# Attention ahead of two feed-forward layers: another order of the maxima on VectorE, other queues for the first loads, and products of zeros on TensorE

## The diff under test

On VectorE the maxima of units 3 and 4 stand behind the low part of the next pair's q, with the third low part of the probabilities between them, and the two steps of the first row scale follow. The first loads of q are issued on SyncE's queue without waiting for GpSimd's zeros, those of k on ScalarE's queue, and beta's load stands behind them. TensorE multiplies zeros (the cleared `v_h`) into bank 7 of PSUM, which nothing reads before it is written again: ten products ahead of the first transposes, four behind them, and twelve in the first pair between its last scores and the transposes of phi.

```diff
--- before.py
+++ after.py
@@ -386,17 +386,21 @@
 
         @block.sync
         def _(sp):
-            sp.dma_start(beta_b[:], beta.partition_broadcast(P)).then_inc(beta_in, 16)
+            def load_tiles(buf, src, m, par):
+                for h in range(2):
+                    sp.dma_start(buf[:, par, 0:4, h, :],
+                                 src[bass.ds(2 * m + h, 1), 0:S0, :].rearrange(
+                                     "o (t p) d -> p (o t) d", p=P)).then_inc(qk_in[par], 16)
+
+            def load_last(buf, src, m, par):
+                sp.dma_start(buf[0:ST, par, 4, :, :],
+                             src[bass.ds(2 * m, 2), S0:S, :].rearrange("h p d -> p h d")
+                             ).then_inc(qk_in[par], 16)
 
             def load_qk(m, par):
                 for buf, src in ((q_in, q_d), (k_in, k_d)):
-                    for h in range(2):
-                        sp.dma_start(buf[:, par, 0:4, h, :],
-                                     src[bass.ds(2 * m + h, 1), 0:S0, :].rearrange(
-                                         "o (t p) d -> p (o t) d", p=P)).then_inc(qk_in[par], 16)
-                    sp.dma_start(buf[0:ST, par, 4, :, :],
-                                 src[bass.ds(2 * m, 2), S0:S, :].rearrange("h p d -> p h d")
-                                 ).then_inc(qk_in[par], 16)
+                    load_tiles(buf, src, m, par)
+                    load_last(buf, src, m, par)
 
             def load_vm(m, par):
                 for h in range(2):
@@ -457,8 +461,11 @@
                 for r in range(1 if n < N1 else 2):
                     store_hid(n, q, r)
 
+            load_tiles(q_in, q_d, 0, 0)
             sp.wait_ge(zeroed, 1)
-            load_qk(0, 0)
+            load_last(q_in, q_d, 0, 0)
+            load_last(k_in, k_d, 0, 0)
+            sp.dma_start(beta_b[:], beta.partition_broadcast(P)).then_inc(beta_in, 16)
             sp.dma_start(z_all[:].rearrange("p m d -> p (m d)"),
                          z_prev.rearrange("b h d -> (b h d)").partition_broadcast(P)
                          ).then_inc(z_in, 16)
@@ -652,6 +659,12 @@
                 if h == 1 and j == 4:
                     last.then_inc(o_done, 1)
 
+            def zeros(count):
+                for _ in range(count):
+                    nc.tensor.matmul(psum[:, 7 * BANK:8 * BANK], v_h[:, 0, 0, :],
+                                     v_h[:, 0:2].rearrange("p t h c -> p (t h c)"), start=True,
+                                     stop=True, skip_group_check=True)
+
             def pair(m, par, first=False, final=False):
 
                 n, old = m - 1, 1 - par
@@ -663,6 +676,8 @@
                     tr_k(m + 1, old)
                     tile_scores(m, par, 1)
                     tile_scores(m, par, 0)
+                    pe.wait_ge(maxed, 5)
+                    zeros(12)
                     tr_phi(m)
                     pe.wait_ge(maxed, UNITS)
                     prob_transposes(m, par, 0)
@@ -817,9 +832,12 @@
                                  w[:, 0], w[:, 1], f == 0, f == F2 - 1)
                 last.then_inc(f_done, 1)
 
+            pe.wait_ge(g_step, 1)
+            zeros(10)
             pe.wait_ge(masks_made, 1)
             tr_q(0, 0)
             tr_k(0, 0)
+            zeros(4)
             pair(0, 0, first=True)
             with pe.Fori(0, PAIRS // 2 - 1) as i:
                 pair(2 * i + 1, 1)
@@ -965,12 +983,12 @@
                 make_norm(m, 2)
                 if not final:
                     lo_q(m + 1, 1 - par)
+                max_unit(m, par, 3)
                 lo(3)
+                max_unit(m, par, 4)
                 row_scale(m, 0, 0)
-                max_unit(m, par, 3)
+                lo(4)
                 row_scale(m, 0, 1)
-                max_unit(m, par, 4)
-                lo(4)
                 max_unit(m, par, 5)
                 row_scale(m, 1, 0)
                 max_unit(m, par, 6)
@@ -1157,6 +1175,10 @@
         @block.scalar
         def _(act):
             act.sem_inc(x_stored, START)
+            for h in range(2):
+                act.dma_start(k_in[:, 0, 0:4, h, :],
+                              k_d[h:h + 1, 0:S0, :].rearrange("o (t p) d -> p (o t) d", p=P)
+                              ).then_inc(qk_in[0], 16)
             act.wait_ge(beta_in, 16)
             nc.scalar.activation(g_tmp[:, 0], beta_b[:], ACT.Exp, scale=-1.0).then_inc(g_exp, 1)
```

## The computation

```python
scores = scale * np.matmul(q, k.transpose(0, 1, 3, 2))
scores = np.where(causal, -1000000000.0, scores)
scores = scores - scores.max(-1, keepdims=True)
a = np.exp(scores)
a /= a.sum(-1, keepdims=True) + 1e-09
local = np.matmul(a, v)
q_p = phi(q)                       # phi(x) = where(x > 0, x, exp(x) - 1) + 1
mem_ret = np.einsum('bhsd,bhde->bhse', q_p, M_prev)
mem_norm = np.einsum('bhsd,bhd->bhs', q_p, z_prev)[..., None] + 1e-06
g = 1.0 / (1.0 + np.exp(-beta))[None, :, None, None]
attn = g * mem_ret / mem_norm + (1 - g) * local
...
g = x @ w_gate                     # x: attn as (2304, 512); d_ff 1536
x = (g * sigmoid(g) * (x @ w_val)) @ w_out
h = x @ w_in                       # d_ff 2048
out = (h * sigmoid(1.702 * h)) @ w_out2
```

## Where the time went without the edit

| what | before |
|---|---|
| time, median of 3 runs (lowest to highest) | 1067.29 us (1067.19 to 1067.44) |
| the profiled execution's own time | 1067.62 us |
| its span | 1065.8 us |
| busy: TensorE products, VectorE, ScalarE, GpSimd | 1034.5, 561.9, 571.0, 447.6 us |
| TensorE's share of the chain that ended last | 82% |
| TensorE busy from 40 to 60 us | 19.48 of 20 us |
| TensorE busy from 20 to 24 us, granted clock | 0.59 of 4 us, 0.76 |
| TensorE's granted clock from 24 to 28 us | 0.50 |

### Its profile

One profiled execution on the slowest core, in us unless ns is written; L12 is line 12 of the kernel. 1 busy time (PEld: TensorE's weight loads), 2 busy tenths in 40 slices (PEclk: granted clock), 3 DMA queues, 4 the chain that ended last, 5 costly groups with the idle time before them and its releaser, 6 DMA issues.

```text
span 1065.8 us, 18710 instructions
## 1 busy us (share of the span) xinstructions
PE 1034.5 (97%) x6136; PEld 966.1 (91%) x6136; DVE 561.9 (53%) x1233; ACT 571.0 (54%) x1280; POOL 447.6 (42%) x434
## 2 busy tenths in 40 slices
PE   4999999999999999999999999999999999999998
PEld 3888888888999999999999999999999988888886
DVE  6888888888975454444653434355233242222221
ACT  4788888897665353443633333376555753233332
POOL 6778778898584141351633301164422750000000
PEclk9999999999899999999999999999999999999999
DMA  7222322320112312124343333124543554344442
GB/s 170 60 53 62 69 49 54 69 47 1 56 53 99 129 61 92 47 90 162 116 144 99 111 105 97 52 104 136 181 158 135 164 191 143 98 126 126 127 127 66
DMA packets 128051, 107.33 MB, mean 101 GB/s; under 512 B 66672, under 2 KB 121968, under 8 KB 127856
## 3 DMA queue, kind: packets, MB, share of 16 engines
q1 hardware_dynamic: 125392, 101.75, 31.6%
q10 hardware_dynamic: 2592, 4.72, 1.3%
HBM read 68.69 MB, written 37.75 MB: 100 GB/s over the span
## 4 chain that ended last, share of the span: by engine, by line
PE 82%; DVE 6%; ACT 5%; issue 5%; DMA 1%; DVEq 1%; ACTq 0%; SPq 0%
PE psum L561 26%; PE psum L563 25%; PE psum L562 25%; PE psum L596 2%; ACT prob L1210 2%; PE psum L624 2%; DVE pT_l L921 2%; DVE prob L930 1%; PE psum L537 1%; ACT pT_h L1186 1%; DMA wo_raw<-in_moe_w_out_dram 1%; ACT qlast_h L1172 1%; DVE xop L1011 1%; DVE negmax L930 0%; ACT wop L1222 0%
## 5 line engine op out<-in xcount | busy, mean ns | idle before, releaser
L561 PE MATMUL psum<-xop,wop 128*128 128x384 f32 x840 | 282.1, 336 | 1.9 <-DVE g_ring L1046 1.4
L563 PE MATMUL psum<-xop,wop 128*128 128x384 f32 x840 | 281.5, 335 | 0.0
L562 PE MATMUL psum<-xop,wop 128*128 128x384 f32 x840 | 281.5, 335 | 0.0
L1017 DVE TENSOR_TENSOR hh<-hs,hh 128x384 fp32r<-128x384 f32 x168 | 111.8, 675 | 200.5 <-ACT hh L1322 200.3
L1322 ACT CAST hh<-hs 128x384 fp32r<-128x384 f32 x168 | 85.9, 513 | 212.0 <-PE psum L563 204.5
L561 PEld LDWEIGHTS psum<-xop,wop 128*128 128x128 f32 x840 | 158.5, 189 | 3.1 <-issue 3.1
L562 PEld LDWEIGHTS psum<-xop,wop 128*128 128x128 f32 x840 | 158.5, 189 | 0.0
L563 PEld LDWEIGHTS psum<-xop,wop 128*128 128x128 f32 x840 | 158.4, 189 | 0.0
L1558 POOL TENSOR_TENSOR wop<-wst,wop 128x512 fp32r<-128x512 f32 x60 | 80.5, 1361 | 89.8 <-ACT wop L1222 89.7
L561 PE MATMUL psum<-wo,hh 128*128 128x512 f32 x288 | 112.1, 389 | 0.1
L562 PE MATMUL psum<-wo,hh 128*128 128x512 f32 x288 | 112.1, 389 | 0.0
(11 more groups left out here) (154 smaller groups left out, 2049.9 us busy)
## 6 DMA issues: line engine op xcount, KB each, us to landing
hid<-v_ring SPq DMA_DIRECT2D x168, 192.0 KB, 1.9
hs<-hid SPq DMA_DIRECT2D x168, 192.0 KB, 2.4
wst<-in_moe_w_in_dram SPq DMA_DIRECT2D x10, 512.0 KB, 4.6
out_dram<-yo ACTq DMA_DIRECT2D x18, 256.0 KB, 3.1
q_in<-in_q_dram SPq DMA_DIRECT2D x32, 128.0 KB, 2.3
k_in<-in_k_dram SPq DMA_DIRECT2D x32, 128.0 KB, 2.4
v_in<-in_v_dram SPq DMA_DIRECT2D x32, 128.0 KB, 2.3
wo_raw<-in_moe_w_out_dram SPq DMA_DIRECT2D x16, 256.0 KB, 3.6
```

Source lines behind the costliest of these rows:

```text
L561: nc.tensor.matmul(dst, ah, bh, start=start, stop=False, skip_group_check=True)
L562: nc.tensor.matmul(dst, ah, bl, start=False, stop=False, skip_group_check=True)
L563: return nc.tensor.matmul(dst, al, bh, start=False, stop=stop, skip_group_check=True)
L1017: nc.vector.tensor_tensor(hh[:, slot, 1], hs[:, slot], hh[:, slot, 0], ALU.subtract).then_inc(hh_lo, 1)
```

## Timing with the edit

New time over old: 0.9939, so faster.

The changed kernel takes 1061.24 us (median of 4 runs, 1059.22 to 1061.67) against 1067.37 us before (1067.19 to 1067.68); the ratio is 0.9939, with a 95% interval of 0.9921 to 0.9956. It is faster by 6.1 us. The profiled execution is the fastest of the four, 1059.22 us with a span of 1057.4 us, so its trace shows 8.4 us less than the trace of before (1065.8 us): 2 us of that are not in the other three runs, and the experiments have to say why.

The account below looks back on a forecast made before the run. The prediction took TensorE as the bound, busy 97% of the span. It summed 5.3 us from the loop's waits and about 3.5 us from the start to 8.8 us, giving 1058.5 us, range 1055 to 1063.5 us.

Parts of the forecast that it names:

- Its sum: Whole kernel: 5.3 us from the attention loop and about 3.5 us from the start, 8.8 us of all.
- most of the wait would go: Attention loop: TensorE's 6.4 us wait for the third query tile's maxima mostly goes, about 0.35 us in each of 15 pairs.
- the third low part and the first row scale could come later unpunished: Attention loop: both come later by one maximum each, but transposes needing them stand behind two microseconds of other TensorE work.
- earlier loads bring the first transposes forward by under 1 us: Kernel start: first transposes, at 7.21 us before, gain under 1 us, since ten zero products fill 4.3 us behind v_h's memset.
- a risk that the prediction named: Slower kernel, chance 0.04: zeros take 5.2 us in a 3.73 us gap, beta loaded last holds ScalarE and DVE; about 1070 us.
- the start gains about 3.5 us: Kernel start: earlier first transposes under 1 us; higher clock, ScalarE's 1.20 us idle and second pair's loads some 3 us more.
- the twelve zeros, 2.6 us, fit in the idle time: Before the phi transposes: twelve zero products at half the 0.43 us spacing take 2.6 us within TensorE's 3.73 us idle time.

## Looking back

### Why the prediction was right, and where its sum was too large

The change was forecast at 1058.5 us, 1055 to 1063.5, and took 1061.24 us against 1067.37: right in direction and within the range. Its sum promised 8.8 us and 6.1 came.

The main cause is the order of VectorE's work in the loop. Before, the maxima of the third query tile stood behind a row scale that waits for ScalarE's exponentials, and TensorE may not write the next tile's scores over the third tile's until those maxima are taken. With the order changed alone, the first loads as before and no zeros, the kernel took 1062.2 us in place of 1067.7, and TensorE's wait for these maxima from 40 to 260 us fell from 6.4 us to 0.2.

- That most of the wait would go, 0.35 us in each of 15 pairs, 5.3 us: right. With loads and zeros held fixed the stretch from the first values to the first feed-forward product is 5.05 us shorter with the new order, 0.34 us a pair. Waits for low parts of the probabilities ahead of transposes grew by 0.3 us in all, from 1.1 to 1.4 us.
- That the third low part and the first row scale could come later unpunished, because TensorE has other work in between: right; in the steady pairs no wait for them appears, and where attention ends it grew by those 0.3 us.
- That earlier loads bring the first transposes forward by under 1 us: right, 0.43 us (7.21 to 6.78 us), because ten products of zeros hold TensorE until then. Little came of it, since a risk that the prediction named came true in part: beta, now loaded behind q and k, holds ScalarE until 6.34 us (3.50 before) and VectorE behind it. Without any zeros the first transposes began at 5.71 us and ScalarE's high part of q was ready at 7.71, but VectorE was busy with its factors from beta and split q only at 9.36 us, so the first scores began at 11.35 us, against 11.55 before. With order and loads but no zeros the first values began at 29.63 and 30.01 us in two kernels, with the order alone at 29.35: the earlier loads by themselves gained nothing there.
- That the start gains about 3.5 us: right in the trace, 3.2 us (31.22 to 28.02 us for the first values). The order of the maxima alone gained 1.87 us at this mark, and taking the zeros out cost 1.4 and 2.0 us in two pairs of traces. In the kernel's time the zeros show only where TensorE's waits between attention and the feed-forward layers are filled with products (1061.14 us without zeros, 1059.5 with them); in the kernel as it was changed they show nothing (1061.1 without, 1061.24 with). The start does not go lower because GpSimd is busy without a pause from 18.85 us to the first values and TensorE waits for its low part of v.
- That the twelve zeros, 2.6 us, fit in the idle time: nearly; the twelve follow each other over 2.6 us from 18.39 us on, and the transposes of phi begin at 21.27 us, 0.5 us after VectorE has made the low parts of k that they wait for (20.03 + 0.74 = 20.77 us).
- The sum was too large by a step that it left unsaid, that what is gained ahead of the feed-forward layers is kept to the end. In the profiled run it was: 8.88 us at the first feed-forward product, 8.4 us at the end. In the three others about 2 us were lost. With 22 products, whose results are dropped, put into TensorE's waits at the hand-over from attention, all four runs took 1059.4 to 1059.7 us; the same products in the kernel before changed nothing (1067.46 against 1067.73 us). So about 1.7 us of the gain depend on TensorE's idle time at the hand-over, and the change is worth 8.0 us when the waits are filled: 0.8 less than the sum. Without the zeros at the start the same filling gained nothing (1061.14 us against 1061.1).

With zeros in TensorE's idle time the granted clock from 20 to 28 us is 1.00; without them, in the kernel with the hand-over filled, it is 0.51 and 0.63, that is, mostly the lower of its two levels (1.2 and 2.4 GHz). The Trainium skill, page "TensorE: Matmul & The Clock Gate", section "What's actually happening", says that the default state is the throttled one and that activity releases the throttle; these windows agree. In the other kernel without zeros the record reads 1.00 from 20 to 28 us, but its 128x512 products took 0.63 us there, against 0.40 with zeros. Nor do zeros hold the clock everywhere: in the trace with zeros and the hand-over filled it is 0.60 from 12 to 16 us, and the first values still began at 28.21 us.

What stays open: the three other runs of the changed kernel left no trace, only their mean granted clocks (0.992 to 0.996, against 0.999 in the run at 1059.2 us). That the clock fell behind the 2.56 us wait in them is a reading of the filled waits that was not shown: the place of the fall was not seen. A fall such as that in the trace of the order alone (0.58 and 0.57 over 8 us) takes about 0.003 off the mean, an estimate from these windows, so the run at 0.992 holds more than one, and falls at the start are not ruled out; nor is it known why filling showed no gain without zeros, where the runs spread over 2.8 us unfilled and 1.9 us filled. The mean clock alone does not give a run's time in every kernel (the kernel before spans 0.992 to 0.998 within 1.3 us). Whether the 8 products ahead of the last values or the 14 in the long wait do it was not tried apart. Nor was beta's load put back to the front with the rest kept.

### What to carry to other kernels

An engine that stands in order should do what frees the busiest engine's buffers first, and what waits for a third engine behind it; look for a short wait of the bound engine that recurs in every round, and ask what stands ahead of its releaser. Work that an engine does only to keep its clock can pay where slower products would lie on the path, and has to be measured in the kernel that it is meant for: zeros at the start were worth 1.6 us with the later waits filled and nothing that was seen without, and the filling of those waits gained nothing in the kernel before, where another engine set the time. A load that is moved back to let others go first needs a look at what waits for it, as beta's here. When a change speeds a stage up, look at the stage behind it for waits that the slower kernel never showed, and judge the gain by several runs and not by the one that was profiled.

### What the runs showed of the hardware beyond that

The mean clock of a run does not say whether a fall was paid: before the change TensorE ran at a granted clock of 0.50 from 272 to 276 us at no cost, and after it a run at 1.00 stood idle in the same work for 2.56 us.

The recorded clock is silent on the first stretch. In the kernel with order and loads but without zeros the granted clock reads 1.00 from 8 to 28 us, yet its 128x512 products took 0.63 us, at 11.9 as at 25.6 us, as long as a like product of the kernel before at a recorded 0.50 (25.79 us).

```profile
11.91 0.63 PE L569 MATMUL psum<-kT_l,qlast_h 128*128 128x512 f32 x1
```

The duration of a known product tells the level there.

The hand-over is set by VectorE beside GpSimd, in both kernels. In the time line of the kernel after:

```profile
265.14 0.94 DVE L1029 TENSOR_TENSOR xop<-t_a,xop 128x768 fp32r<-128x768 f32 x1
...
265.36 2.42 POOL L1627 TENSOR_TENSOR t_a<-x 128x768 f32<-128x768 f32 x1 [4.09 <-DVE t_b L1145]
...
266.01 2.59 DVE L1029 TENSOR_TENSOR xop<-t_c,xop 128x768 fp32r<-128x768 f32 x1
...
267.86 2.44 POOL L1630 TENSOR_TENSOR t_b<-x,t_a 128x768 f32<-128x768 f32 x1
```

The same subtraction takes VectorE 0.94 us ahead of GpSimd's and 2.59 us beside it: the one that starts at 266.01 us ends at 268.60, 0.82 us behind the end of GpSimd's operation (265.36 + 2.42 = 267.78), so it seems to do its work only then. Three such operations of 2.6 us stand in a row ahead of the copy for which TensorE waits 2.56 us; in the kernel before there are three of 2.58 to 2.59 us from 274.09 us on. The Trainium skill, page "SBUF — State Buffer", section "SBUF: two separate sides", calls the port pair that VectorE and GpSimd share an exclusive lock that is held for the whole instruction, not a split of bandwidth; these rows agree.
